# Attention's scores and outputs in one place of each quad of an fp32 retention and MLP kernel

## What was changed

Scores get two banks of their own (4 and 5) beside those of the outputs (6 and 7), so a quad has two pairs of banks in turn where it had three. `attn_step(n)` issues the scores of chunk n+1 and then the outputs of chunk n, ahead of product 6; the products of a quad then follow as 6, 5, 7, 3, then 1 and 2 of the next quad, then 4. In the fold `attn_step` stands behind every odd step. The gate chains of C11 and C21 are exchanged: C21 takes one ScalarE and two VectorE instructions, C11 three and one. The orders of loads, stores, copies, adds and gates on the other engines follow from that, and one wait ahead of the down projection goes.

```diff
-        Y, KV = 6, 7
+        S, Y, KV = 4, 6, 7
...
-        squared = {c: sem(f"squared{c}") for c in (C11, C12)}
-        clipped = {c: sem(f"clipped{c}") for c in (C22, C21)}
+        squared = {c: sem(f"squared{c}") for c in (C21, C12)}
+        clipped = {c: sem(f"clipped{c}") for c in (C22, C11)}
...
         def up_banks(n):
-            return 2 * (n % 3), 2 * (n % 3) + 1
+            return 2 * (n % 2), 2 * (n % 2) + 1
...
# sync engine, fold: loads of chunks 2 to 5
-                if k in (4, 6, 8):
-                    load_chunk(k // 2)
+                if k in (3, 5, 7, 9):
+                    load_chunk((k + 1) // 2)
...
# sync engine, quads
+                if more and 1 <= q <= CPB:
+                    if chunk + 2 < CPB * BATCH:
+                        load_k_cols(chunk + 2)
+                        load_q(chunk + 2)
+                    if chunk + 1 < CPB * BATCH:
+                        load_kv(chunk + 1)
...
             def attn_scores(n):
                 if n > 0:
-                    pe.wait_ge(y_scaled, n)
-                    if before % CPB < CPB - 1:
-                        pe.wait_ge(state_added, (CPB - 1) * (before // CPB) + before % CPB + 1)
+                    pe.wait_ge(probs_ready, n)
...
+            def attn_step(n):
+                if n + 1 < CPB * BATCH:
+                    attn_scores(n + 1)
+                attn_out(n)
...
             def up(n, p):
                 if p == 1:
-                    if n >= 3:
-                        pe.wait_ge(gate_done[C21], n - 2)
+                    if n >= 2:
+                        pe.wait_ge(gate_done[C21], n - 1)
...
# TensorE, fold
-                if 2 <= n < 2 + 2 * CPB:
-                    (attn_scores, attn_out)[n % 2](n // 2 - 1)
+                if n == 1:
+                    attn_scores(0)
+                if n % 2 and 0 <= n // 2 - 1 < CPB:
+                    attn_step(n // 2 - 1)
...
# TensorE, quads
-                if chunk is not None:
-                    attn_scores(chunk)
-                up(n, 6)
-                up(n, 5)
+                if b < BATCH - 1 and 1 <= q <= CPB:
+                    attn_step(CPB * (b + 1) + q - 1)
+                for p in (6, 5, 7, 3):
+                    up(n, p)
                 if n < LAST:
                     up(n + 1, 1)
-                up(n, 7)
-                if chunk is not None:
-                    attn_out(chunk)
-                up(n, 3)
-                if n < LAST:
                     up(n + 1, 2)
                 up(n, 4)
...
             down(dn, 1, 0)
-            pe.wait_ge(gate_done[C21], LAST - 1)
             down(dn, 2, 0)
...
# ScalarE, quads with attention (after relu of C21 and C12 of the quad before)
+                if b < BATCH - 1 and 1 <= q <= CPB:
+                    relu(C11, n)
                     snap(C12, n)
+                    snap(C22, n)
+                    decay_state(CPB * (b + 1) + q - 1)
...
# VectorE, quads with attention (after gate of C21 and C12 of the quad before)
+                if chunk is not None:
                     gate(C11, n)
+                    attn_y(chunk)
+                    if chunk + 1 < CPB * BATCH:
+                        attn_probs(chunk + 1)
```

More of the change, by code:

```diff
@@ L466, in _ @@
                     load_chunk(1)
+                if k in (3, 5, 7, 9):
+                    load_chunk((k + 1) // 2)
                 if k in (1, 3, 5, 7, 8, 9):
                     load_unit(UP_UNIT + (1, 3, 5, 7, 8, 9).index(k))
-                if k in (4, 6, 8):
-                    load_chunk(k // 2)
-            load_chunk(5)
+            load_chunk(6)
             for n in range(LAST + 1):
@@ L486, in _ @@
                     load_unit(DOWN_UNIT + n - (LAST - 6))
-                if more and q == 0:
-                    load_chunk(CPB * (b + 1))
-                if more and q == QUADS - 1:
-                    store_g(C12, n - 1)
-                    store_g(C21, n - 1)
-                    store_g(C11, n)
[L493 to L514, removed]
+                if n == 0:
+                    load_k_cols(CPB + 1)
+                    load_q(CPB + 1)
+                if b > 0 and q == 1:
+                    store_g(C11, n - 1)
+                if n > 0:
+                    store_g(C21, n - 1)
+                    store_g(C12, n - 1)
+                if b > 0 and q in (0, 1):
+                    store_g(C22, n - 1)
+                if more and 1 <= q <= CPB:
[4 more added lines that the diff above has]
+                        load_kv(chunk + 1)
+                if not (b > 0 and q == 0):
+                    store_g(C11, n)
+                    if not (more and q == QUADS - 1):
+                        store_g(C22, n)
                 if LAST - 5 <= n < LAST - 1:
@@ L593, in attn_scores @@
             def attn_scores(n):
-                before = n - 1
                 parity = n % 2
@@ L605, in attn_scores @@
                         rows = slice(HD * h, HD * h + HD)
-                        last = nc.tensor.matmul(ps[:, Y + h, a * P:(a + 1) * P],
+                        last = nc.tensor.matmul(ps[:, S + h, a * P:(a + 1) * P],
                                                 k_cols(n)[rows, a * P:(a + 1) * P],
@@ L616, in attn_out @@
                 pe.wait_ge(v_scaled, n + 1)
+                if n > 0:
+                    pe.wait_ge(y_scaled, n)
+                    b, place = divmod(n - 1, CPB)
+                    if place < CPB - 1:
+                        pe.wait_ge(state_added, (CPB - 1) * b + place + 1)
                 if in_batch > 1:
@@ L670, in up @@
                 if p == 1:
-                    if n >= 3:
-                        pe.wait_ge(gate_done[C21], n - 2)
+                    if n >= 2:
+                        pe.wait_ge(gate_done[C21], n - 1)
                     else:
-                        pe.wait_ge(fold_copied, (6, 8, 8)[n])
+                        pe.wait_ge(fold_copied, (6, 8)[n])
                     if b == 0:
@@ L775, in _ @@
                 b, q = divmod(n, QUADS)
-                chunk = CPB * (b + 1) + q - 1 if b < BATCH - 1 and 1 <= q <= CPB else None
-                if chunk is not None:
-                    attn_scores(chunk)
-                up(n, 6)
-                up(n, 5)
+                if b < BATCH - 1 and 1 <= q <= CPB:
+                    attn_step(CPB * (b + 1) + q - 1)
+                for p in (6, 5, 7, 3):
+                    up(n, p)
                 if n < LAST:
                     up(n + 1, 1)
-                up(n, 7)
-                if chunk is not None:
-                    attn_out(chunk)
-                up(n, 3)
-                if n < LAST:
                     up(n + 1, 2)
@@ L978, in _ @@
             for k in range(len(FOLD_STEPS)):
-                if k % 2 and 0 <= k // 2 - 1 < CPB:
-                    decay_state(k // 2 - 1)
+                if k % 2 == 0 and 0 <= k // 2 - 2 < CPB:
+                    decay_state(k // 2 - 2)
                 if k + W3_SLOTS < len(FOLD_STEPS):
@@ L987, in _ @@
                     store_fold(ROW_DONE_AT[k])
-                if k in (5, 7, 9, 11, 12, 13):
-                    unit_high((5, 7, 9, 11, 12, 13).index(k))
+                if k in (4, 6, 8, 10, 11):
+                    unit_high((4, 6, 8, 10, 11).index(k))
                 if k in (9, 11):
@@ L998, in _ @@
                 b, q = divmod(n, QUADS)
+                if n > 0:
+                    relu(C21, n - 1)
                 if b < BATCH - 1 and q == QUADS - 1:
@@ L1005, in _ @@
                     x_high(5, b + 1)
-                    relu(C21, n - 1)
                     relu(C11, n)
+                    x_high(7, b + 1)
                     snap(C11, n + 1)
-                    x_high(7, b + 1)
                     x_high(3, b + 1)
@@ L1019, in _ @@
                     relu(C11, n)
-                    relu(C21, n - 1)
-                    relu(C22, n)
                     continue
+                if n > 0:
+                    relu(C12, n - 1)
+                if b > 0 and q == 1:
+                    relu(C22, n - 1)
                 if n == LAST:
-                    relu(C12, n - 1)
-                    relu(C11, n)
                     snap(C12, n)
@@ L1038, in _ @@
                     continue
-                if b > 0 and q == 1:
+                if b < BATCH - 1 and 1 <= q <= CPB:
+                    relu(C11, n)
                     snap(C12, n)
-                    relu(C12, n - 1)
+                    snap(C22, n)
+                    decay_state(CPB * (b + 1) + q - 1)
+                else:
+                    snap(C12, n)
                     snap(C22, n)
                     relu(C11, n)
[L1044 to L1056, removed]
+                relu(C22, n)
                 if n == 0:
@@ L1061, in _ @@
                 snap(C11, n + 1)
-                if n in (2, 3):
-                    unit_high(UP_UNIT + 4 + n)
-                relu(C22, n)
+                if n in (0, 2, 3):
```

(74 more changed lines are left out.)

## What the kernel has to compute

```
# retention, 4 batches, 8 heads, 768 steps, head size 64
state = gamma * state + k_t v_t^T ;  y_t = scale * q_t state
# first layer, 3072 tokens, 512 -> 2048 -> 512
h = x @ w_in
g = where(h >= 1, h, where(h <= -1, 0, (h + 1)**2 / 4))
x = g @ w_out
# second layer, 512 -> 1024 -> 1024 -> 512
out = ((x @ w1) * (x @ w2)) @ w3 @ w_out2
```

## Where the time went without the edit

| what | value |
|---|---|
| time, median of 3 | 971.65 us (969.57 to 973.06) |
| profiled execution's own time | 972.26 us |
| its span in the trace | 970.5 us |
| TensorE busy | 952.9 us (98%) |
| VectorE busy | 728.4 us (75%) |
| ScalarE busy | 520.5 us (54%) |
| GpSimd busy | 132.2 us (14%) |
| mean DMA rate | 148 GB/s |

### Its profile

How to read it: one execution, slowest core, us unless ns; L and a number is a source line. 1 busy time by engine, 2 the same in 40 slices (tenths; PEclk the granted TensorE clock), 3 DMA queues, 4 the chain that set the end, 5 groups by cost and what they waited for, 6 DMA issues and landing times.

```text
span 970.5 us, 16413 instructions
## 1 busy us (share of the span) xinstructions
PE 952.9 (98%) x6322; PEld 913.6 (94%) x6322; DVE 728.4 (75%) x1011; ACT 520.5 (54%) x836; POOL 132.2 (14%) x140
## 2 busy tenths in 40 slices
PE   8999999999999998999999999999999999999998
PEld 7778989999999998899999999999999999999998
DVE  5688779778868899997769588877455463798874
ACT  4456768668667888644444445544123132444453
POOL 1644100000100343000000021530000003100000
PEclk9999999999999999999999999999999999999999
DMA  9846444653643585344262624531221115445331
GB/s 334 263 145 198 153 161 127 201 170 106 206 158 113 172 273 170 145 139 171 83 227 82 228 82 142 179 111 61 90 90 57 50 58 178 145 163 188 116 137 66
DMA packets 78639, 144.02 MB, mean 148 GB/s; under 512 B 7521, under 2 KB 47201, under 8 KB 78561
## 3 DMA queue, kind: packets, MB, share of 16 engines
q1 hardware_dynamic: 76896, 140.87, 42.7%
q10 hardware_dynamic: 1664, 2.10, 0.6%
HBM read 90.51 MB, written 52.43 MB: 147 GB/s over the span
## 4 chain that ended last, share of the span: by engine, by line
PE 75%; DVE 13%; DMA 5%; ACT 3%; issue 3%; SPq 1%; ACTq 0%; DVEq 0%
PE ps L659 35%; PE ps L725 32%; DMA q_cols<-in_chunks 2%; DVE weights L1217 2%; PE ps L647 2%; PE ps L606 2%; DVE u_buf L1296 2%; DVE g_buf L1299 2%; DVE x_parts L1332 2%; PE ps L634 2%; DMA w_raw<-in_w 2%; DVE x_parts L1274 1%; DVE raw L1315 1%; PE ps L624 1%; PE ps L629 1%
## 5 line engine op out<-in xcount | busy, mean ns | idle before, releaser
L659 PE MATMUL ps<-x_parts,weights 128*128 128x384 f32 x2688 | 480.4, 336 | 5.2 <-DVE g_buf L1285 3.2
L659 PEld LDWEIGHTS ps<-x_parts,weights 128*128 128x128 f32 x2688 | 464.0, 188 | 15.2 <-issue 5.2
L725 PE MATMUL ps<-x_parts,weights 128*128 128x384 f32 x2016 | 352.0, 335 | 3.6 <-DVE x_parts L1332 2.5
L725 PEld LDWEIGHTS ps<-x_parts,weights 128*128 128x128 f32 x2016 | 349.1, 188 | 6.4 <-DVE x_parts L1332 4.2
L928 ACT CAST x_parts<-raw 128x768 fp32r<-128x768 f32 x168 | 139.5, 837 | 165.9 <-PE ps L725 137.5
L1332 DVE TENSOR_TENSOR x_parts<-raw,x_parts 128x768 fp32r<-128x768 f32 x168 | 161.5, 965 | 60.3 <-ACT x_parts L928 60.0
L973 ACT COPY p_buf<-ps 128x384 f32<-128x384 f32 x96 | 46.1, 480 | 144.3 <-PE ps L659 102.8
L1393 DVE TENSOR_TENSOR p_buf<-ps,p_buf 128x384 f32<-128x384 f32 x96 | 53.2, 554 | 82.1 <-PE ps L659 80.6
L1315 DVE TENSOR_TENSOR raw<-raw 128x768 f32<-128x768 f32 x96 | 91.7, 956 | 0.8
L1152 POOL TENSOR_TENSOR raw_regions<-raw_regions 128x256 f32<-128x256 f32 x25 | 24.3, 970 | 453.9 <-DMA raw_regions<-in_w_up 218.7
L899 ACT ACTIVATE u_buf<-g_buf,half 128x384 f32<-128x384 f32 x96 | 58.3, 614 | 40.6 <-DVE g_buf L1285 26.7
(11 more groups left out here) (74 smaller groups left out, 671.1 us busy)
## 6 DMA issues: line engine op xcount, KB each, us to landing
raw<-g_scratch SPq DMA_DIRECT2D x64, 384.0 KB, 4.4
g_scratch<-g_buf SPq DMA_DIRECT2D x96, 192.0 KB, 1.9
k_rows<-in_chunks SPq DMA_DIRECT2D x24, 512.0 KB, 4.9
p_scratch<-p_buf SPq DMA_DIRECT2D x64, 192.0 KB, 1.9
raw<-p_scratch SPq DMA_DIRECT2D x32, 384.0 KB, 6.0
raw_regions<-in_w_up SPq DMA_DIRECT2D x14, 512.0 KB, 4.7
k_cols<-in_chunks SPq DMA_DIRECT2D x24, 256.0 KB, 4.1
q_cols<-in_chunks SPq DMA_DIRECT2D x24, 256.0 KB, 4.2
```

What stands on the lines that cost most here:

```text
L659: last = nc.tensor.matmul(ps[:, bank, 0:TB], weights[:, region, op, w, kc * P:(kc + 1) * P], x_parts[:, slot, x, kc * TB:(kc + 1) * TB], s ...
L725: last = nc.tensor.matmul(ps[:, lo + mp, 0:TB], weights[:, region, op, w, mp * P:(mp + 1) * P], x_parts[:, slot, x, jj * TB:(jj + 1) * TB] ...
```

## Forecast, written ahead of the run

The prediction took TensorE as the bound, busy for 952.9 of 970.5 us. Its terms, -3, -0.5, -2.5 and +2, came to about -4 us: 967.7 us, range 961.5 to 973.

## Timing with the edit

The edit cost 1.6% of the run time.

The changed kernel takes 988.72 us (median of 4, 987.12 to 988.93) against 971.62 us before: a ratio of 1.0164, 95% interval 1.0149 to 1.0179. It is 17 us slower. The forecast was 967.7 us, and the time lies above its range.

The account below looks back on a forecast made before the run.

Parts of the forecast that it names:

- 1 us for the copies: Where a batch begins, three-step gate chains stand ahead of ScalarE's copy of product 6's bank; charged 1 us.
- the 977 us: Slower case: values half a microsecond late in each of 18 quads, copy waits recurring in the last batch; about 977 us.
- The saving of the merged place: One piece of attention per quad instead of two saves 0.13 to 0.2 us in each of 18 quads, 2.3 to 3.6 us.
- 138 products: Far from attention, 138 products of an up quad take 24.43 us, 0.177 us each; basis for the cost of being cut off.
- The late values: Keys and values, one buffer in later batches, needed about 8 us after they can be asked for, might arrive late.
- the masked scores (1.4 us) and the query loads (1.6 us): TensorE waits expected to go: scores computed a chunk ahead, query loads asked for earlier; 2.5 of 3.0 us counted.
- A second query wait: In the fold the next queries are needed one step sooner after their buffer comes free; charged 1 us.
- The two pairs of banks: Only two bank pairs left for quads; with product 7 following sooner, ScalarE's copy has about a microsecond of slack.

## Afterwards

### Why the prediction was wrong

The kernel became 17 us slower (988.72 against 971.62 us) because TensorE, which was 98% busy, got new waits: for ScalarE copies that now stood behind gate chains, and for loads that were now held up behind stores that wait for gates. With the copies put first in three quads and the loads issued ahead of the stores, and nothing else changed, the kernel took 975.09 us, 1.0027 of the time before: 13 of the 17 us. The forecast had 1 us for the copies and nothing for the loads in its sum. The measured 988.72 us lies beyond even the 977 us that it gave for late values and copy waits together.

1. *The saving of the merged place was right in a quad and too large in the sum.* The forecast took 0.13 to 0.2 us per quad with attention from the matmuls' slower pace beside small ones (its "138 products" are matmuls; a product is six), 3 us in all. An undisturbed quad went from 10.87 to 10.67 us. But with both late feeds cured, TensorE's busy time over a whole batch of six such quads fell only from 78.84 to 78.57 us, and the batch took 79.30 us instead of 79.10. Over the whole kernel its busy time fell from 952.9 to 951.1 us, both at full clock. So 1.8 us is what the traces show of the 3 us, and waits used it up.

2. *The copies behind gate chains were named and sized far too small.* The forecast charged 1 us, without a working, for ScalarE's copy of product 6's bank coming late where a batch begins. Measured: 2.53, 2.81 and 2.75 us of idle TensorE, 8.1 us, and 10.4 us in the whole span with the later waits of the last batch, where the kernel before waited 0.4 us for such copies. ScalarE's gate steps take about 0.6 us each, and there are waits between them: C11's chain needs the scratch buffer of C22's, so ScalarE stood 0.97 us until VectorE's gate had run, and it came late already, from the quad before. Product 6 was ready at about 255.8 us and its copy began at 259.31 us. With the copies put first in those quads alone the kernel took 985.26 us, and the two waits in batches with attention were gone. In the last batch the wait only moved (0.95 and 2.17 us for 2.75), to a copy that still stood behind three gate chains.

3. *The late values were named as the strongest way to the other side, and put at nothing in the sum.* The forecast counted about 8 us from when the load can be asked for to when the values are needed. In the trace the load of keys and values was issued 2.8 us after the outputs had freed its buffer (111.7 and 114.49 us), because the queue's order puts two stores ahead of it that wait for gates; in the kernel before, such loads were issued within 1 us. It landed by 120.36 us, GpSimd scaled the values in 2.69 us, and TensorE waited 2.79 us. Such waits, 4.7 us, and one of 1.26 us for a query load, 6.0 us together, stood in the first batch almost alone, and not as half a microsecond in every quad. With the loads issued ahead of the stores, and nothing else, the kernel took 982.03 us and every one of these waits was gone.

   That multiplication took 1.04 us elsewhere; here it ran beside a VectorE subtraction with two SBUF inputs, 2.02 us long. The Trainium skill, page "GPSIMD Engine Reference", section "1. Specifications", says that GpSimd shares its SBUF interfaces with VectorE and contends with VectorE instructions that have two SBUF inputs; the trace agrees, 2.69 against 1.04 us. It came with the late landing here: with the loads first the multiplication of this chunk ran beside no such subtraction and took 1.05 us.

4. *The two causes hide each other in part.* Alone, copies first gave back 0.36% and loads first 0.56%; together 1.37%. The intervals of the times are too wide to show by themselves that 1.37 is more than the sum, but the trace shows 1.9 us of it: with only the copies cured, 2.3 us of waits for values appeared in the later batches, where there had been 0.40. A quad that had been standing still had hidden its late load.

5. *Waits that the change should remove came back elsewhere.* The forecast took 2.5 us from the masked scores (1.4 us) and the query loads (1.6 us) that TensorE had waited for. In the changed kernel it waited 1.8 us for masked scores in the fold, now because VectorE makes the sums of the tokens' blocks (51.3 to 55.0 us) before the next mask, and 1.26 us for the query load of point 3. That term was about zero. A second query wait, 1.23 us in the fold, is the one that the forecast had charged with 1 us, rightly.

6. *The half clock was not in the sum.* Behind the 2.75 us wait in the last batch the trace shows a granted clock of 0.50, the lower of TensorE's two levels (1.2 against 2.4 GHz), for about 3 us, and 0.50 likewise behind the 1.8 us wait in the fold. I estimate 1.5 us lost in each place: in the fold 10.42 us from scores to scores where the kernel with both cures, at full clock, takes 8.84; in the last batch from the granted clock of the three stretches behind the wait.

The two pairs of banks: the forecast feared them for leaving ScalarE's copy too little slack, and copies are what TensorE waited for. No wait for the gate that frees a pair is in the list. How much of the copy waits is due to the two pairs, and how much to ScalarE's order, is shown for two places only, where the order alone cured them. The exchange of the gate chains is not to blame: with it undone and all else kept, the kernel took 993.38 us, and TensorE's waits for copies rose from 10.4 to 18.5 us.

Left open: the last 2.5 us over the kernel before, with both cures in (975.09 against 972.59 us on that chip). The traces put them in the last batch, where TensorE waits 7.0 us for copies and adds, against 3.6 us before. No run changed the order there beyond one quad, and none gave back the third pair of banks.

### What to carry to other kernels

When a bottleneck engine has no slack, size a change by walking the queues of the engines that feed it. Here a copy of half a microsecond began 3.5 us after its input was ready, because everything written ahead of it on ScalarE, with its own waits, came first; and a transfer started at its issue, 2.8 us after its buffer came free. Put what the bottleneck waits for ahead of what only has to be done sometime (copies before gate chains, loads before stores). And expect that one late feed can hide another: cure both before judging either.

### What the runs showed that was not expected

The same idle time did not always bring the clock down: behind a 2.81 us wait in the changed kernel the clock stayed full (1.00 in every stretch from 258 to 264 us), behind 2.75 us it went to half. With loads first, the 2.53 us wait of the first later batch was followed by half clock, where the changed kernel's had not been (that kernel, TensorE busy, granted clock, DMA share, GB/s):

```profile
170.00:172.00 2.00, 1.23 (x4) 0.61 1.01 385
172.00:174.00 2.00, 2.00 (x8) 0.54 0.58 214
174.00:176.00 2.00, 2.00 (x14) 1.00 0.00 0
```

Its 30 matmuls took 6.89 us instead of 5.50. What decides between the two is not shown. It also spreads the times: of the four executions with the copies first, the two at a mean granted clock of 0.995 took 4 to 5 us longer than the two at 0.998 and 1.000. The Trainium skill, page "TensorE: Matmul & The Clock Gate", section "Part 1: The HAM clock gate", gives the clock gate itself a full and a half level only; where a stretch lies wholly in the low one, the trace agrees (0.50).
